# Pass one of a fused attention and MLP kernel: key decays in PSUM, odd level-0 queries left in place, score banks and order changed

**Profiler page.** The page is one execution under the profiler, slowest core; times in us unless marked ns, Lnnn a source line. Parts: engine busy times, 40 slices in busy tenths (PEclk is TensorE's granted clock), DMA queues, the critical chain, the costliest instruction groups (busy, mean ns, idle before and its releaser), DMA issues.

```text
span 424.7 us, 10448 instructions
## 1 busy us (share of the span) xinstructions
PE 397.2 (94%) x4324; PEld 376.4 (89%) x4324; DVE 264.3 (62%) x523; ACT 169.3 (40%) x349; POOL 151.4 (36%) x165
## 2 busy tenths in 40 slices
PE   1766889999999999999999999999999999999997
PEld 1765879889898899999989999999899999899996
DVE  4987689899645574456644434124796762796762
ACT  3788445676241665113341121112564220565210
POOL 2999431989602571002000206672026010026000
PEclk9999989999999999999999999999999999999999
DMA  7991237654334000000051484530000002000002
GB/s 260 414 410 47 78 151 235 240 170 136 127 140 140 4 2 2 2 2 2 2 168 57 138 363 109 152 112 2 0 2 1 2 18 95 0 0 2 0 20 93
DMA packets 13080, 41.36 MB, mean 97 GB/s; under 512 B 1512, under 2 KB 5610, under 8 KB 12266
## 3 DMA queue, kind: packets, MB, share of 16 engines
q1 hardware_dynamic: 9648, 24.16, 17.4%
q0 software_dynamic: 1008, 13.01, 8.0%
q10 hardware_dynamic: 2378, 3.54, 2.4%
HBM read 37.16 MB, written 4.72 MB: 99 GB/s over the span
## 4 chain that ended last, share of the span: by engine, by line
PE 85%; POOL 4%; issue 3%; ACT 2%; DVE 2%; DMA 2%; SPq 0%; POOLq 0%; DVEq 0%; ACTq 0%
PE PS L1338 23%; PE PS L1340 22%; PE PS L1339 22%; PE PS L1366 4%; PE PS L1422 3%; POOL R L508 3%; PE PS L1433 2%; DMA R<-r_dram 2%; PE PS L1400 1%; POOL WP L493 1%; PE PS L1387 1%; PE PS L1539 1%; PE PS L1370 1%; PE PS L1490 1%; ACT RM L683 1%
## 5 line engine op out<-in xcount | busy, mean ns | idle before, releaser
L1160 DVE SCALAR_TENSOR_TENSOR HL<-PS,HH 128x384 fp32r<-128x384 f32 x48 | 26.7, 557 | 78.1 <-ACT HH L823 78.1
L823 ACT ACTIVATE HH<-PS 128x384 fp32r<-128x384 f32 x48 | 23.6, 491 | 93.2 <-PE PS L1340 93.2
L1338 PE MATMUL PS<-W2H,HH 128*128 128x384 f32 x144 | 49.7, 345 | 0.0
L1340 PE MATMUL PS<-W2H,HL 128*128 128x384 f32 x144 | 48.2, 335 | 0.0
L1339 PE MATMUL PS<-W2L,HH 128*128 128x384 f32 x144 | 48.2, 334 | 0.0
L1338 PE MATMUL PS<-UTH,W1H 128*128 128x384 f32 x138 | 47.8, 346 | 0.4 <-DVE UTL L1125 0.4
L1340 PE MATMUL PS<-UTH,W1L 128*128 128x384 f32 x138 | 46.2, 335 | 0.0
L1339 PE MATMUL PS<-UTL,W1H 128*128 128x384 f32 x138 | 46.1, 334 | 0.0
L508 POOL TENSOR_TENSOR R<-R,WP 128x384 f32<-128x384 f32 x40 | 40.0, 1002 | 10.0 <-ACT UR L685 5.5
L973 DVE TENSOR_TENSOR KW<-KW,WP 128x384 f32<-128x384 f32 x40 | 32.9, 826 | 8.8 <-PE PS L1366 8.2
L1340 PE MATMUL PS<-SGH,ZL 128*128 128x384 f32 x96 | 32.1, 334 | 0.0
(11 more groups left out here) (164 smaller groups left out, 986.5 us busy)
## 6 DMA issues: line engine op xcount, KB each, us to landing
KW<-kw_dram SPq DMA_DIRECT2D x6, 768.0 KB, 7.1
RAW<-w_dram SPq DMA_DIRECT2D x12, 384.0 KB, 4.1
R<-r_dram SPq DMA_DIRECT2D x8, 384.0 KB, 6.7
V<-v_dram SPq DMA_DIRECT2D x8, 288.0 KB, 6.8
W1H<-w_dram POOLq DMA_DIRECT2D x1, 2304.0 KB, 9.9
W2H<-w_dram POOLq DMA_DIRECT2D x1, 2304.0 KB, 9.4
SGH<-w_sgt_dram POOLq DMA_DIRECT2D x1, 2304.0 KB, 11.7
RAW<-w_sgt_dram SPq DMA_DIRECT2D x6, 384.0 KB, 3.3
```

The source lines that it names most:

```text
L823: act.activation(HH[:, f % HSLOT, :], hidden_bank(n, f), ACT.Relu).then_inc(s_hh, 1)
L1160: dve.scalar_tensor_tensor(HL[:, f % HSLOT, :], hidden_bank(n, f), 0.0, HH[:, f % HSLOT, :].bitcast(F32), ALU.max, ALU.subtract).then_inc( ...
L1338: pe.matmul(dst, lh, rh, start=start, stop=False)
L1340: return pe.matmul(dst, ll, rh, start=False, stop=stop)
```

**Starting point.**

| what | value |
|---|---|
| time, median of 3 | 426.53 us (426.43 to 430.75) |
| profiled execution: its own time, its span | 426.7 us, 424.7 us |
| granted TensorE clock, mean | 0.996 |
| TensorE matmuls, busy share of the span | 94% |
| VectorE, ScalarE, GpSimd, busy share | 62%, 40%, 36% |
| chain that ended last, share by engine | PE 85%, POOL 4%, issue 3%, ACT 2%, DVE 2%, DMA 2% |

**Computes.**

```python
# decayed linear attention, per batch and head (2 x 8 heads, 768 tokens, head_dim 48)
for t in range(S):
    cur = outer(u * k[t], v[t])
    y[t] = r[t] @ (state + cur)
    state = w[t][:, None] * state + outer(k[t], v[t])
# x = y of all heads, 2 x 768 x 384; then
u = x + real(fft(fft(x, axis=1), axis=2))
x = u + relu(norm(u) @ w_ch1) @ w_ch2
# and a second, gated MLP with a 768 x 768 mix over tokens and a 384 -> 1024 -> 384 projection
```

**Modification.**

`R` and a new first half `UR` become one buffer `QU` of two rows of 768. ScalarE now writes only the queries of even tokens, scaled by the bonus, into the odd columns of `UR`; the odd queries are read in place by a matmul whose moving operand takes both rows. So `update_r` of level 0 has to wait for the level-0 scores (`s_first`, a semaphore of its own). For pairs 0 and 1, ScalarE copies the key decays of levels 1 and then 2 to 5 into PSUM banks 4 to 7 (`keep_decays`), and `update_k` reads them there. GpSimd forms the decays of levels 1 to 4 of pairs 0 and 1 right behind each level-0 update. The keys of pairs 2 and 3 are prepared by VectorE. Scores of pairs 2 and 3 go to banks 4 to 7, tails of pairs 0 to 2 to 0 to 3; level 0 of pair 2 is scored ahead of level 5 of pairs 0 and 1, that of pair 3 right behind it.

```diff
...
 places = (region_w, region_e, w2_at, second, second + BUNDLE, second, second + BUNDLE, second)
-R, KW, V, AT, WP, UK, UR, KT, ST = [], [], [], [], [], [], [], [], []
+R, KW, V, AT, WP, UK, UR, KT, ST, QU = [], [], [], [], [], [], [], [], [], []
 for q, place in enumerate(places):
     cursor[0] = place
-    R.append(sb(f"R{q}", [P, S]))
+    QU.append(sb(f"QU{q}", [P, 2, S]))
+    UR.append(QU[q][:, 0, :])
+    R.append(QU[q][:, 1, :])
     KW.append(sb(f"KW{q}", [P, 2, S]))
...
     UK.append(sb(f"UK{q}", [P, S]))
-    UR.append(sb(f"UR{q}", [P, S]))
     assert cursor[0] <= place + BUNDLE
...
     KT.append(sb(f"KT{q}", [P, NC, P]))
+    cursor[0] = place
     ST.append(sb(f"ST{q}", [P, NCH - 1, HD]))
 def blocks(buffer):
...
 s_rm0, s_rm = sem("s_rm0"), sem("s_rm")
-s_uk_dve, s_uk_act, s_ur, s_scores = sem("s_uk_dve"), sem("s_uk_act"), sem("s_ur"), sem("s_scores")
+s_uk_dve, s_uk_act, s_ur = sem("s_uk_dve"), sem("s_uk_act"), sem("s_ur")
+s_first, s_scores = sem("s_first"), sem("s_scores")
 s_upr, s_upk = sem("s_upr"), sem("s_upk")
-s_wp_dve, s_wp_pool = sem("s_wp_dve"), sem("s_wp_pool")
+s_wp_dve, s_wp_pool, s_kd = sem("s_wp_dve"), sem("s_wp_pool"), sem("s_kd")
 s_k = [sem("s_k0"), sem("s_k1")]
...
 def scores(q):
...
-    at = 2 * (q % 2) if q < LANES else 0
+    at = 2 * q if q < LANES else 0
     return PS[:, at:at + 2, 0:NC * C].rearrange("p a (c n) -> p a c n", c=NC)
...
 def right_scores(q, lev):
...
-    at = 2 * (q % 2) + lev % 2 if q < LANES else q % 2
+    at = 2 * q + lev % 2 if q < LANES else q % 2
     return PS[:, at, 0:NC * C].rearrange("p (a c n) -> p a c n", a=2, c=NC)
...
 def right_queries(q, lev):
...
 def tail_bank(q, x):
...
-    banks = ((4, 5), (6, 7), (4, 5), (0, 2))[q] if q < LANES else (0, 1)
+    banks = ((0, 1), (2, 3), (0, 1), (4, 6))[q] if q < LANES else (0, 1)
     return PS[:, banks[x], :]
...
 def y_banks(q):
...
-    return ((4, 5), (6, 7), (6, 7), (1, 3))[q] if q < LANES else (0, 1)
+    return ((0, 1), (2, 3), (2, 3), (5, 7))[q] if q < LANES else (0, 1)
...
 def kv_of(q, k):
...
+def key_decay(q, lev, n=None):
...
+    bank, at = (4 + q, 0) if lev == 1 else (6 + q, (S >> 2) - (S >> lev))
+    return PS[:, bank, at:at + (n or S >> (lev + 1))]
...
+def key_decays_at(q, lev):
...
+    return q < 2 and lev >= 1
...
+def decays_kept(q, lev):
...
+    return q + 1 if lev == 1 else q + 3
...
 def chunk_decay(q, k):
...
         engine.wait_ge(s_wp_dve, q + 1)
+    elif q < 2:
+        engine.wait_ge(s_wp_pool, 4 * q + lev if lev < NLEV - 1 else 9 + q)
     else:
...
 def wait_prepared(engine, q):
...
-    if q < 2:
+    if q < LANES:
         engine.wait_ge(s_uk_dve, 2 * q + 2)
     else:
-        engine.wait_ge(s_uk_act, 2 * (q - 2) + 2)
-    engine.wait_ge(s_ur, 2 * q + 2)
+        engine.wait_ge(s_uk_act, 2 * (q - LANES) + 2)
+    engine.wait_ge(s_ur, q + 1)
...
+def wait_scores(engine, q, lev):
...
+    if lev == 0:
+        engine.wait_ge(s_first, q + 1)
+    else:
+        engine.wait_ge(s_scores, counted(q, NLEV - 1, lev - 1))
...
             pool.wait_ge(s_kw[q], 16)
-            pool.wait_ge(s_r[q], 16)
-            wait_prepared(pool, q)
+            wait_scores(pool, q, 0)
         else:
...
-    for lev in range(NLEV):
+    for q in range(2):
+        update_r(q, 0)
+        for lev in range(1, NLEV - 1):
+            decays(q, lev)
+    for lev in range(1, NLEV):
         for q in range(2):
-            level(q, lev)
+            update_r(q, lev)
+        if lev == 3:
+            for q in range(2):
+                decays(q, NLEV - 1)
         if lev == 4:
...
         bonus, queries = UCOL[:, q % HP:q % HP + 1], R[q][:, :]
-        act.activation(by_parity(UR[q][:, :], 0), by_parity(queries, 0), ACT.Copy, scale=bonus).then_inc(s_ur, 1)
-        act.copy(by_parity(UR[q][:, :], 1), by_parity(queries, 1)).then_inc(s_ur, 1)
+        act.activation(by_parity(UR[q][:, :], 1), by_parity(queries, 0), ACT.Copy, scale=bonus).then_inc(s_ur, 1)
...
     def right_blocks(q, lev):
...
         if lev >= 3:
-            act.wait_ge(s_scores, step(q, lev - 2))
+            wait_scores(act, q, lev - 2)
         elif q >= LANES:
-            act.wait_ge(s_scores, step(q, 0))
+            wait_scores(act, q, 0)
         elif q >= 2:
-            act.wait_ge(s_scores, step(q - 2, lev + 2 + lev % 2 * 2))
+            wait_scores(act, q - 2, lev + 2 + lev % 2 * 2)
         if q < 2 and lev == 1:
...
+    def keep_decays(q, levels):
...
+        wait_decays(act, q, max(levels) - 1)
+        n = sum(S >> (lev + 1) for lev in levels)
+        at = wbase(levels[0])
+        act.copy(key_decay(q, levels[0], n), by_parity(WP[q][:, at:at + 2 * n], 1)).then_inc(s_kd, 1)
...
     def move(q):
...
         half = C // 2
-        act.wait_ge(s_scores, step(q, NLEV - 1))
+        wait_scores(act, q, NLEV - 1)
         act.wait_ge(s_picked, picks(q, MASKED - 1))
...
     prepare(1)
+    for q in range(2):
+        keep_decays(q, (1,))
     for lev in range(1, NLEV):
...
             right_blocks(q, lev)
-        if lev in (2, 4):
-            prepare_k(1 + lev // 2)
+        if lev == 1:
+            for q in range(2):
+                keep_decays(q, (2, 3, 4, 5))
         if lev in (3, 5):
...
 def _(dve):
     def prepare_keys(q):
...
-        dve.wait_ge(s_k[q], 16)
+        dve.wait_ge(s_k[q] if q < 2 else s_kw[q], 16)
         if q == 0:
...
             dve.wait_ge(s_upk, step(q, lev - 1))
-            dve.wait_ge(s_scores, step(q, lev))
+            wait_scores(dve, q, lev)
         left = split(KW[q][:, 0, :], length)[:, :, 0, :]
-        right_decay = decay_of(q, lev).rearrange("p (m two) -> p m two", two=2)[:, :, 1:2]
+        if key_decays_at(q, lev):
+            dve.wait_ge(s_kd, decays_kept(q, lev))
+            right_decay = key_decay(q, lev).rearrange("p (m l) -> p m l", l=1)
+        else:
+            right_decay = decay_of(q, lev).rearrange("p (m two) -> p m two", two=2)[:, :, 1:2]
         dve.tensor_tensor(left, left, right_decay.broadcast_to([P, S // length // 2, length]), ALU.mult
...
     def pick(q, lev):
...
         length = 1 << lev
-        dve.wait_ge(s_scores, step(q, lev))
+        wait_scores(dve, q, lev)
         if lev == 0:
...
             keep(q, lev)
+        if lev in (2, 4):
+            prepare_keys(1 + lev // 2)
...
             if 2 <= q < LANES:
-                pe.wait_ge(s_moved, 2 * (q - 1))
+                pe.wait_ge(s_upk, step(1, 1 if q == 2 else NLEV - 1))
             if q >= LANES:
...
                     continue
+                queries = slice(at.start + 1, at.stop, 2)
                 for a in range(2):
-                    last = pe.matmul(scores(q)[parts[x], a, c, :], UK[q][heads[a], at], UR[q][heads[a], at],
+                    last = pe.matmul(scores(q)[parts[x], a, c, :],
+                                     UK[q][heads[a], at],
+                                     QU[q][heads[a], :, queries].rearrange("p two m -> p m two"),
                                      start=True, stop=True)
-        last.then_inc(s_scores, 1)
+        last.then_inc(s_scores if lev else s_first, 1)
...
     def transpose_k(q):
...
         pe.wait_ge(s_upk, step(q, NLEV - 1))
+        if q < 2:
+            pe.wait_ge(s_moved, 2 * q + 2)
         if q == 2:
...
     for lev in range(NLEV):
+        if lev == NLEV - 1:
+            score(2, 0)
         for q in range(2):
             score(q, lev)
+    score(3, 0)
...
         for q in range(2, 4):
-            score(q, lev)
+            if lev:
+                score(q, lev)
         if lev == 0:
...
     across(3)
-    unread(6, 5)
+    unread(6, 4)
     for n in range(CHUNKS):
...
```

**Predicted.** Behind the first transform PE bounds the kernel (94% busy), so only the front end can give time back, where GpSimd's chain sets pair 2's start. 426.5 - 2.5 + 1.0 = 425.0 us, range 421.8 to 427.4 us.

**Outcome.** The edit cost 1.2% of the run time.

| | before | after |
|---|---|---|
| median | 427.83 us (425.51 to 430.75, 6 runs) | 435.45 us (429.68 to 436.16, 6 runs) |
| ratio, 95% interval | | 1.0122 (1.0079 to 1.0165) |
| profiled execution: its own time, its span | 426.7 us, 424.7 us | 436.16 us, 434.1 us |
| granted TensorE clock, mean of the profiled one | 0.996 | 0.988 |
| TensorE starts the first transform | 66.76 us | 71.02 us |

What follows compares the result with a forecast made beforehand.

Steps and rivals of the forecast that it cites:

- Most of the 4.1 us is absorbed; I charge 1.0 us of PE waiting.: Behind the front end, pair 5's level-0 multiplication waits for its scores until 80.37 us; 1.0 us of the delay charged.
- that slack: ScalarE's slack ahead of the second hidden tile, given as 0.76 us, with weights' low parts and next levels queuing up.
- the strongest way to the other side: Moved products hold up pass one's level 1 and ScalarE blocks 2.5 us in first hidden tiles: 428.5 us; no separate chance.
- I put the front end 2.5 us shorter.: Pass one, up to about 68 us: moved decay products and faster products, less added waits and key preparations, save 2.5 us.
- key products: VectorE in pass one: with decays in PSUM, nearer 0.55 than 1.64 us where it ran beside GpSimd.
- GpSimd's query products: Pass one: GpSimd's own products perhaps 0.1 us shorter each, 1 to 1.5 us over ten.
- pair 2's first update: Pass one: GpSimd's chain of products sets when pair 2's queries start, 29.81 us before, and the next stage follows.
- that a level-0 update waits for its scores was put at 0.5 us: Pass one: a level-0 update waits for its pair's scores instead of ScalarE's copy, costing about 0.5 us.
- The 491 ns named for one decay product: Pass one: time by the page for each of pair 0's three decay products, moved into GpSimd's wait for pair 1's queries.
- the 1.5 us for three of them: Pass one: pair 0's three decay products together, 1.5 us, move into GpSimd's waiting time.

**Why the prediction was wrong.**

**The main cause.** It is level 0 of pairs 4 to 7, here the late pairs, spread over the transform and the first MLP, where TensorE bounds the kernel. Odd queries that stay in place have to be scored before GpSimd may multiply them. With this part alone put into the kernel before, the ratio was 1.0100 (1.0063 to 1.0137); with it alone taken out of the changed kernel it was 0.9996 (0.9957 to 1.0035). The full change had 1.0122 (1.0079 to 1.0165).

**Level 0 of pair 5 has to wait for its scores, 4.1 us later than before: "Most of the 4.1 us is absorbed; I charge 1.0 us of PE waiting."** That the wait would cost TensorE time was right, its size was not, and of the places it had one of two; this is the term that failed worst. Against the transform's start, the second chunk of the first MLP begins 5.2 us later (83.91 against 78.74 us). Of this the wait alone is worth 3.3 us, shown by a kernel that keeps it and reads a contiguous operand (82.07 us, against 78.73 us with the late pairs as before). In that pair of kernels pair 5's update came 4.3 us later, so about 1 us was absorbed and not most. The delayed update stands in a chain that runs through three engines in order: GpSimd does three weight parts of nearly 2 us each between its updates of levels 0 and 2, ScalarE waits 2.75 us for the level-2 update in front of a relu, where its slack was 0.76 us, and TensorE waits for ScalarE's copies at the scores of levels 4 and 5, for 1.7 us in the changed kernel and not at all before. The prediction named that slack and a blocking of 2.5 us, in the first hidden tiles, as the strongest way to the other side, yet gave them no weight in the sum. It looked at pair 5 alone. Pair 7 has the same wait just ahead of the second chunk: its update waits 3.65 us for the scores, ScalarE 2.19 us for the update, and TensorE's wait for the chunk's operands grew from 0.40 to 1.66 us. A delay of 4.1 us less a slack of 0.76 us would have given 3.3 us as well, but that this is the measured number is in part luck, since 1.3 us of the loss lie at pair 7.

**A term that was missing.** The scores of level 0 read an operand that alternates between two rows. The 48 small matmuls of a pair went from 0.93 to 1.23 us, on the path that bounds. Four times 0.3 us is 1.2 us; the lags, the distances from the transform's start to the second chunk, give 1.3 to 1.8 us. At the first hidden tile, with two of the four done, the distance from the transform's start had grown by 0.63 us (19.33 to 19.96 us), and with the contiguous operand it was 19.34 us. The prediction charged nothing for it.

**"I put the front end 2.5 us shorter."** It failed too. With pass one changed and the late pairs as before, the run at full clock took 425.57 us, against 425.56 to 426.44 us before. Several local steps came true: key products went from 800 to 552 ns, GpSimd's query products from 1020 to 944 ns, and pair 2's first update moved from 29.81 to 28.98 us. One term was too small: that a level-0 update waits for its scores was put at 0.5 us, and in the changed kernel pair 1's update starts 1.9 us behind the end of ScalarE's copy (12.57 against 10.70 us), where it was 0.2 us (10.82 against 10.66 us). The 491 ns named for one decay product stand on the page for another engine's operation; GpSimd's decay products have a mean of 486 ns, so the 1.5 us for three of them hold. Then pair 3's update waited 1.73 us for its scores, which waited for the PSUM bank that holds the last key decays, and stood at 32.35 us against 32.13 us before (31.27 to 32.72 us in three more profiles of the same pass one). The change made this wait itself: the copy that shortened VectorE's products took a bank that the next stage wanted. Without level 5 in that bank, the update came 0.6 us sooner after pair 2's and the ratio was 0.9962 (0.9923 to 1.0000). By one profile of it about 1 us of the 2.5 us is to be had; where the rest went is not shown.

**The clock.** The prediction had no term for it. Four of the six runs of the changed kernel had a mean clock of 0.980 to 0.988 and took over 435 us; in the profiled one TensorE ran at half clock for 10.24 us of pass one, from 42.7 us on, after a wait of 1.71 us at 39.8 us. The kernel before was below 0.99 in 6 of 25 runs. This adds to the median and not to the cause: at full clock, the changed pass one with the late pairs as before took 425.57 us, and the kernel before with the late pairs changed 430.62 us; and at a clock of 0.980 the changed kernel took 435.58 and 435.75 us against 430.48 us before. With more matmuls ahead of that point four runs took 433.11 to 434.31 us, and in the profiled one the clock fell only behind 58 us; but so it did in a kernel without these matmuls whose TensorE had been idle for the same 1.7 us. Why it was four of six runs is open.

**What to carry to other kernels.**

Taking a copy away by reading in place turns "may start when the copy is made" into "may start when the reader is done". Before doing it in every stage of a kernel that shares a helper, look at each stage for how far ahead of its reader the writer runs: in pass one both were next to each other, and the change there as a whole cost nothing that could be measured (0.9996); in the gaps of the MLP the writer was 3.2 us ahead of the reader and this lead was what fed the next levels. Look at each place: the update of the last of the four pairs stood some 70 us behind that of the first, and its wait cost 1.3 us by itself. When one engine's order of instructions mixes fed work with the bounding path's own, charge a delay in full beyond the least slack in that order; here 3.3 of 4.3 us came through. And a change of layout has a price at its reader too, 0.3 us for each of four scorings here.

**What the runs showed of the hardware.**

A 64-column moving operand that alternates between two rows 3 KB apart, at every second element of each, costs about a third more than a contiguous one: 1.23 against 0.93 us for 48 matmuls, in each of the four scorings behind pass one and in no relation to the wait, since the kernel that keeps the wait has 0.93 us. At the very start of the kernel, at 6 and 11 us, the 48 matmuls took 1.56 us with either operand.

With one operand of a VectorE product read from PSUM instead of SBUF, its mean went from 800 to 552 ns, and its spread from 546 to 1644 ns down to 541 to 556 ns; the query products that GpSimd ran in the same stretch went from 1020 to 944 ns. GpSimd's decay product of 24 elements fell from 530 to 226 ns; it was also moved to another moment, so how much of that is the operand's doing is not shown.

TensorE's granted clock showed two levels only, 1.00 (2.4 GHz) and 0.50 (1.2 GHz); the page "TensorE: Matmul & The Clock Gate" of the Trainium skill (section What's actually happening) names the same two, set by how busy the engine has been. This case agrees so far as the falls came behind stretches with TensorE partly idle (0.51 us busy between 40 and 42 us, 2.21 us between 58 and 62 us), but one such stretch, 0.31 us busy between 58 and 60 us in the changed kernel, was followed by none, and neither was one of 0.05 us busy between 39.8 and 41.5 us in the kernel with the contiguous operand and the wait kept.
